# Token rows of an attention stage: three fp32r products of high and low parts in place of one fp32 product

## The diff under test

`p1_t` is replaced by `p1_hi` and `p1_lo` (fp32r), `st_x` by `st_hi` and `st_lo` (fp32r). ScalarE copies the turned probabilities out of PSUM as the high part, VectorE subtracts it from the same banks to make the low part, and `token_rows` sums three products: high by high, high by low, low by high. The old `st_x` stays, without its logit columns and at another address, for the transposes at the start. GpSimd fills `st_hi` and `st_lo` with zeros after the other constants; VectorE then writes the state rows' four high and four low parts, ahead of its copy of the turned expert rows (`en_t`) and of the first batch. The low parts lie where the routing tables come later. Two unused semaphores go too.

```diff
@@ -128,11 +128,12 @@
         st_t = a2r.new("st_t", [P, B * NP, 2 * NS])
         s1 = a2r.new("s1", [P, NI, H * NS])
         prob1 = a2r.new("prob1", [P, 2, NI, H * NS])
-        p1_t = a2r.new("p1_t", [P, NI, NG, P])
+        p1_hi = a2r.new("p1_hi", [P, NI, NG, P], F32R)
         prob2 = a2r.new("prob2", [P, NG, S])
         p2_t = a2r.new("p2_t", [P, NI, H * NS])
 
-        st_x = a3r.new("st_x", [P, B * NG, 4 * D + E])
+        st_x = Region(SLOTS + 16 * KB, 16 * KB).new("st_x", [P, B * NG, 4 * D])
+        st_hi = a3r.new("st_hi", [P, B * NG, 4 * D + E], F32R)
         sread_t = a3r.new("sread_t", [P, NP, B * NS])
         x_t = a4r.new("x_t", [P, 2, KD, P])
         strow = a4r.new("strow", [P, NST, DM])
@@ -148,6 +149,8 @@
         ones_r = a5r.new("ones_r", [P, P], F32R)
         oh_b = a5r.new("oh_b", [P, NT, P], F32R)
         oh_a = a5r.new("oh_a", [P, NT, MT + 1], F32R)
+        st_lo = Region(at["oh_b"][0], at["oh_b"][1]).new("st_lo", [P, B * NG, 4 * D + E], F32R)
+        p1_lo = Region(at["oh_a"][0], at["oh_a"][1]).new("p1_lo", [P, NI, NG, P], F32R)
         io_b = a5r.new("io_b", [P, P])
         io_a = a5r.new("io_a", [P, 48])
         io_m = a5r.new("io_m", [P, 48])
@@ -251,7 +252,8 @@
         exp1 = sem("exp1")
         sum1 = sem("sum1")
         pr1 = sem("pr1")
-        at_ps, at_sb = sem("at_ps"), sem("at_sb")
+        at_ps, at_hi, at_sb = sem("at_ps"), sem("at_hi"), sem("at_sb")
+        st_high = sem("st_high")
         xr_ps, xr_sb = sem("xr_ps"), sem("xr_sb")
         lg_sb = sem("lg_sb")
         max2 = sem("max2")
@@ -593,6 +595,13 @@
                 pool.iota(tokrow[32 * q:32 * q + 32, NX:NT], pattern=[[4 * T, NST]], base=S + q * T - 256,
                           channel_multiplier=1, allow_small_or_imprecise_dtypes=True).then_inc(consts, 1)
 
+            pool.wait_ge(consts, N_CONST)
+            for k, part in enumerate((st_hi, st_lo)):
+                if k:
+                    pool.wait_ge(consts, N_CONST + 1)
+                pool.memset(part[:, :, :].bitcast(F32), 0.0).then_inc(consts, 1)
+            pool.wait_ge(consts, N_CONST + 2)
+
             def settle():
 
                 pool.sem_inc(settled, 1)
@@ -793,6 +802,10 @@
                     s1_copy(b, 1)
                     hi_chunk0(b, par)
                 if old:
+                    for k in range(2):
+                        act.wait_ge(at_ps, 2 * (b - 1) + (k + 1))
+                        act.activation(p1_hi[:, 2 * k:2 * k + 2, :, :].rearrange("p i g s -> p (i g s)"),
+                                       bank[6 + k][:, :], ACT.Copy).then_inc(at_hi, 1)
 
                     act.wait_ge(sr_ps, b)
                     for q in range(2):
@@ -1139,8 +1152,10 @@
                     if i == 1:
                         pe.wait_ge(sr_sb, 2 * o + 2)
                     for g in range(NG):
-                        t = mm(row_banks(i)[:, g, 0:4 * D + E], p1_t[:, i, g, :],
-                               st_x[:, bass.ds(o * NG + g, 1), :].rearrange("p m n -> p (m n)"), True, True)
+                        for p_, x_ in ((p1_hi, st_hi), (p1_hi, st_lo), (p1_lo, st_hi)):
+                            t = mm(row_banks(i)[:, g, 0:4 * D + E], p_[:, i, g, :],
+                                   x_[:, bass.ds(o * NG + g, 1), :].rearrange("p m n -> p (m n)"),
+                                   p_ is p1_hi and x_ is st_hi, p_ is p1_lo)
                     t.then_inc(xr_ps, 1)
 
             def step(b, par):
@@ -1385,6 +1400,15 @@
             dve.reciprocal(en1["iv"][:, :], en1["iv"][:, :]).then_inc(prep_v, 1)
             dve.wait_ge(prep_v, 6)
             dve.tensor_scalar(emb_sb[:, :], emb_sb[:, :], en1["iv"][:, 0:1], None, ALU.mult).then_inc(prep_v, 1)
+            dve.wait_ge(consts, N_CONST + 2)
+            for q in range(4):
+                dve.tensor_copy(st_hi[32 * q:32 * q + 32, :, D * q:D * q + D],
+                                st_n[32 * q:32 * q + 32, :, :]).then_inc(st_high, 1)
+            for q in range(4):
+                dve.wait_ge(st_high, q + 1)
+                dve.tensor_tensor(st_lo[32 * q:32 * q + 32, :, D * q:D * q + D], st_n[32 * q:32 * q + 32, :, :],
+                                  st_hi[32 * q:32 * q + 32, :, D * q:D * q + D].bitcast(F32),
+                                  ALU.subtract)
             dve.wait_ge(prep_p, 5)
             dve.tensor_copy(en_t[:, :, :].rearrange("p k e -> p (k e)"), bank[7][:, 0:KD * E]).then_inc(prep_v, 1)
 
@@ -1449,11 +1473,13 @@
                     dve.tensor_scalar(sm2["bias2"][:, :], sm2["max2"][:, :], -SCALE, None, ALU.mult).then_inc(max2, 1)
                 if old:
                     for k in range(2):
-                        dve.wait_ge(at_ps, 2 * o + (k + 1))
+                        dve.wait_ge(at_hi, 2 * o + (k + 1))
                         if not fixed(o, 0):
                             dve.wait_ge(xr_ps, o * NI)
-                        dve.tensor_copy(p1_t[:, 2 * k:2 * k + 2, :, :].rearrange("p i g s -> p (i g s)"),
-                                        bank[6 + k][:, :]).then_inc(at_sb, 1)
+                        dve.tensor_tensor(p1_lo[:, 2 * k:2 * k + 2, :, :].rearrange("p i g s -> p (i g s)"),
+                                          bank[6 + k][:, :],
+                                          p1_hi[:, 2 * k:2 * k + 2, :, :].rearrange("p i g s -> p (i g s)").bitcast(F32),
+                                          ALU.subtract).then_inc(at_sb, 1)
 
                     dve.wait_ge(w_high, o + 1)
                     dve.tensor_tensor(w_lo[:, 0, bass.ds(o, 1), :, :].rearrange("p c a f -> p (c a f)"),
@@ -1477,8 +1503,11 @@
                     dve.tensor_copy(sumsq[:, bass.ds(o * NI, NI)], ss4[:, :]).then_inc(ssq_c, 1)
                 if fixed(b, 0):
                     dve.wait_ge(prep_p, 6)
-                    dve.tensor_copy(st_x[:, :, 4 * D:4 * D + E],
-                                    bank[6][:, 0:B * NG * E].rearrange("p (m e) -> p m e", e=E)).then_inc(prep_v, 1)
+                    tail = bank[6][:, 0:B * NG * E].rearrange("p (m e) -> p m e", e=E)
+                    dve.tensor_copy(st_hi[:, :, 4 * D:4 * D + E], tail).then_inc(st_high, 1)
+                    dve.wait_ge(st_high, 5)
+                    dve.tensor_tensor(st_lo[:, :, 4 * D:4 * D + E], tail, st_hi[:, :, 4 * D:4 * D + E].bitcast(F32),
+                                      ALU.subtract).then_inc(prep_v, 1)
 
             batches(dve, step)
 
```

More of the change, by code:

```diff
@@ L239, in build @@
         part_high = [sem(f"part_high{a}") for a in range(2)]
-        w_tmp = sem("w_tmp")
         w1_high = sem("w1_high")
-        w_pool = sem("w_pool")
         prep_v = sem("prep_v")
```

## The program it belongs to

```python
def _attn_ref(x, state):            # x (8, 8, 512, 64), state (8, 8, 32, 64)
    scores = scale * np.matmul(x, state.transpose(0, 1, 3, 2))
    a = softmax(scores)             # over the 32 state rows
    xread = np.matmul(a, state)     # the token rows
    scores2 = scale * np.matmul(state, x.transpose(0, 1, 3, 2))
    a2 = softmax(scores2)           # over the 512 tokens
    sread = np.matmul(a2, x)        # the state rows
    return np.concatenate([xread, sread], axis=2)

x = attention(x, state)             # 4608 rows of 512
x = moe(x)                          # logits = normalised x @ expert rows, one expert for each row
return gated_network(x)             # (silu(x @ wg) * (x @ wv)) @ wo
```

## Baseline

| what | us |
|---|---|
| median of 3 runs (1512.93 to 1515.19) | 1514.74 |
| the profiled execution, its own time | 1516.8 |
| span of that execution in the trace | 1515.2 |
| TensorE busy in the span | 1453.7 (96%) |
| attention stage, one batch in the steady part (from one `turn_prob2` to the next) | 16.8 |
| GpSimd's last constant written, and its next operation (line 617) | 8.30, 20.77 |
| ScalarE: one `row_copy`, 128x528 out of PSUM (line 771), mean | 0.614 |
| VectorE: high part subtracted from 128x512 in PSUM (line 1639), mean | 0.686 |

### Its profile

One profiled execution on the slowest core, in us unless ns is written; L12 is line 12 of the kernel. 1 busy time (PEld: TensorE's weight loads), 2 busy tenths in 40 slices (PEclk: granted clock), 3 DMA queues, 4 the chain that ended last, 5 costly groups with the idle time before them and its releaser, 6 DMA issues.

```text
span 1515.2 us, 25984 instructions
## 1 busy us (share of the span) xinstructions
PE 1453.7 (96%) x8094; PEld 1305.0 (86%) x8095; DVE 737.6 (49%) x1330; ACT 534.4 (35%) x935; POOL 214.5 (14%) x257
## 2 busy tenths in 40 slices
PE   8999999999979899997999999999999999999998
PEld 8888878887767778776998899899989988998996
DVE  4777743335464444413554455445445544553452
ACT  5554423234353344422322332332333223323322
POOL 3333222221212112004001100210120010000000
PEclk9999899999999999999999999999999999999999
DMA  5663664346474656314575475747466754756584
GB/s 112 161 175 95 223 214 142 136 140 210 167 270 169 211 197 230 114 64 139 198 295 201 175 259 198 284 165 290 174 231 225 298 197 161 260 203 257 218 317 139
DMA packets 116862, 299.75 MB, mean 198 GB/s; under 512 B 44680, under 2 KB 56456, under 8 KB 107536
## 3 DMA queue, kind: packets, MB, share of 16 engines
q1 hardware_dynamic: 92224, 232.04, 43.7%
q10 hardware_dynamic: 15504, 38.02, 6.5%
q0 software_dynamic: 9024, 28.32, 6.0%
HBM read 240.66 MB, written 57.67 MB: 197 GB/s over the span
## 4 chain that ended last, share of the span: by engine, by line
PE 77%; DVE 5%; ACT 5%; issue 4%; ACTq 4%; DMA 2%; DVEq 1%; POOL 1%; POOLq 0%
PE banks L1009 41%; PE banks L1311 32%; ACT w_hi L859 1%; DMA wst<-wsp 1%; PE banks L1227 1%; ACTq L359 1%; DVE w_lo L1606 1%; ACTq L358 1%; PE banks L1290 1%; ACTq L901 1%; DVE yrow L1601 1%; ACT pre_h L914 1%; PE banks L1216 1%; ACTq L360 1%; POOL prob L625 1%
## 5 line engine op out<-in xcount | busy, mean ns | idle before, releaser
L1311 PE MATMUL banks<-xo_hi,wst 128*128 128x384 f32 (+1 forms) x2016 | 489.8, 326 | 5.1 <-DVE xo_lo L1678 3.8
L1311 PEld LDWEIGHTS banks<-xo_hi,wst 128*128 128x128 f32 x2016 | 357.2, 189 | 6.0 <-issue 4.0
L1311 PE MATMUL banks<-xo_lo,wst 128*128 128x384 f32 (+1 forms) x1008 | 328.8, 326 | 0.0
L1009 PE MATMUL banks<-ost,ht_hi 128*128 128x512 f32 x816 | 252.6, 391 | 0.0
L1311 PEld LDWEIGHTS banks<-xo_lo,wst 128*128 128x128 f32 x1008 | 190.2, 189 | 0.2
L1009 PEld LDWEIGHTS banks<-ost,ht_hi 128*128 128x128 f32 x816 | 152.0, 188 | 30.6
L1009 PE MATMUL banks<-ost,ht_lo 128*128 128x512 f32 x408 | 158.9, 390 | 0.0
L1684 DVE TENSOR_TENSOR ht_lo<-hall,ht_hi 128x768 fp32r<-128x768 f32 (+1 forms) x72 | 65.8, 914 | 143.0 <-ACT ht_hi L960 142.8
L1009 PE MATMUL banks<-w_hi,hid_hi 128*128 (+1 forms) x296 | 118.2, 399 | 14.8 <-DVE hid_lo L1639 12.8
L701 POOL DMA_INDIRECT yg<-ys,pos_i x29 | 36.7, 1266 | 572.3 <-PE banks L1290 491.0
L1009 PE MATMUL banks<-w_lo,hid_hi 128*128 (+1 forms) x296 | 117.3, 396 | 0.0
(11 more groups left out here) (211 smaller groups left out, 2063.7 us busy)
## 6 DMA issues: line engine op xcount, KB each, us to landing
wst<-wsp SPq DMA_DIRECT2D x72, 1792.0 KB, 7.4
ost<-osp SPq DMA_DIRECT2D x72, 512.0 KB, 5.4
raw_a<-in_moe_w SPq DMA_DIRECT2D x48, 256.0 KB, 4.3
raw_b<-in_moe_w SPq DMA_DIRECT2D x48, 256.0 KB, 5.5
wsp<-pre_h ACTq DMA_DIRECT2D x24, 448.0 KB, 2.7
wsp<-pre ACTq DMA_DIRECT2D x24, 448.0 KB, 3.4
ys<-yrow ACTq DMA_DIRECT2D x37, 256.0 KB, 2.1
x_in<-in_x SPq DMA_DIRECT2D x32, 256.0 KB, 4.4
```

What stands on the lines that cost most here:

```text
L1009: return pe.matmul(o, lhs, rhs, start=start, stop=stop)
L1311: m = pe.matmul(bank[s0 + to][:, 0:n], wst[c % 3][:, kt, h, wop, :], x_[:, xop_, kt, 0:n], start=start and kt == 0 and h == 0 and x_ is xo_hi,
```

## Timing with the edit

New time over old: 1.0156, so slower.

The changed kernel took 1539.39 us (median of 6 runs, 1536.77 to 1541.94), the kernel before 1514.87 us in the same comparison: a ratio of 1.0156, with a 95% interval of 1.014 to 1.0172. That is 24.5 us more, outside the range of the prediction and nearly five times the forecast 5.2 us.

The account below looks back on a forecast made before the run. The prediction took the attention stage's chain of waits through TensorE, ScalarE, VectorE and GpSimd as the bound. Start 4.4, steady batches 1.0 and last batch -0.2 summed to +5.2, 1520 us, range 1516.5 to 1525.5.

Parts of the forecast that it names:

- the prediction's first sentence: Whole kernel: only the attention stage changes, so no time was put on the expert stage.
- The start: Before batch 0: GpSimd's fills, then VectorE's copies and subtractions to 23.5 us, delay the first `sm_max`; +4.4 us.
- a fall of TensorE's clock: Batch 0: TensorE idles some 3 us more; if its clock is lowered for that, some us come on top.
- The steady batches: Attention stage: later first tile against cheaper products, net 0.15 us a batch, seven times: +1 us.
- The longer way of the probabilities: Each batch: probabilities pass ScalarE (0.6), then VectorE (0.69), instead of one 0.65 copy; first tile starts about 0.45 us later.
- the first tile's saving: First tile of the token rows in each batch: 1.07 us becomes 0.75, 0.3 saved.
- the forecast saving of 0.2 us: Last batch of the attention stage: all four tiles lie on the path, about -0.2 us.
- The products: Token rows on TensorE: three fp32r products of 264 columns take about 0.37 us, against 0.535 for each fp32 product.
- The rival for a better outcome: Start and batches: subtractions at 0.70 us, shorter first tile wins 0.2 a batch; 1515.4 us; same 0.20, faster 0.07.

## Afterwards

### Why the prediction was wrong

The main cause of the measured 24.5 us is a wait for instructions in a stage that the change doesn't touch. VectorE runs the expert tiles in a loop of 367 instructions. The change gave VectorE nine more instructions ahead of that loop, so that the loop starts at place 482 of its instructions instead of 473. From then on each of the four jumps back to the loop's head cost 4.25 us from the branch to the first instruction, instead of 0.3: 16 us. With nine instructions that do nothing put into the kernel before, and no other edit, the time rose by 15.8 us (1515.28 to 1531.09); with the changed kernel's loop moved on by 119 instructions that are never run, 17.5 of the 24.5 us went (it took 1522.25 us, 7.0 over the kernel before). The instruction queue carried 72 packets where the waits occur, 52 and 53 where they don't, and in the changed kernel two of them start inside each wait.

The Trainium skill, "Runtime: NRT & Kernel Launch", section "Instruction fetch mechanics", states that an engine keeps only a small window of its instruction stream, refilled in order, and that a taken branch to a target outside the window has to wait for a fetch. The traces agree with that much: the same branch took 0.3 us or 4.25, by the loop's place alone. How large the window is and at which places the loop fits into it isn't shown by these runs; they show that place 473 and place 601 fit, and that place 482 doesn't.

The step that failed is the prediction's first sentence, that only the attention stage changes: it put the expert stage at nothing. The diff's arithmetic does lie in the attention stage, but it also lengthens the instruction streams of VectorE and three other engines ahead of later loops. In the profiled executions the expert stage grew by 17.2 us. The four waits make 16 of them; the rest is of the size by which this stage differs between kernels without the waits (476.2 to 478.7 us) or with them (493.5 to 495.1).

The start was sized right, with one part left out of the number. The prediction had VectorE's writes of the state's high and low parts end at 23.5 us and the first maximum of the scores 4.4 us later than before; it came at 23.83 instead of 19.39, 4.4 later. The prediction named a fall of TensorE's clock as an extra. It came: after 3.5 us of idling the granted clock was 0.53 over the next 7 us, 14 matmuls that only keep TensorE busy took 2.91 us instead of 1.73 and the 64 short products before them 3.19 instead of 2.04, and the first turn of the state's probabilities came 5.3 us late, not 4.4.

The steady batches were mis-sized. The prediction had a net 0.15 us a batch; it was 0.33, and 2.4 us over all seven batches instead of 1. The longer way of the probabilities (ScalarE, then VectorE) was sized well: TensorE starts the first tile 0.48 us later, forecast 0.45. But the first tile's saving was 0.12 us instead of 0.3: from its first product to its row copy it takes 1.10 us, 1.22 before. Six starts 0.12 us apart were counted as the tile's time; the second product starts 0.22 us after the first and not 0.12, and the last product's own 0.28 us comes on top. In the last batch the forecast saving of 0.2 us didn't come either: from the turn to the end of the last row copy it takes 6.2 us, 6.1 before.

The products did get cheaper, as forecast: starts 0.12 us apart, so 0.36 for three in place of 0.535 for one of fp32. It paid 0.12 us in a batch's first tile and nothing in tiles 1 to 3, which wait for the row copies and not for TensorE.

In the attention stage the terms are 5.2 us (first turn of the token probabilities at 40.26 instead of 35.06), 2.4 and 0.1, which add up to the 7.7 us by which the expert stage starts later; 17.2 us come in the expert stage. What follows the expert stage was 1.8 us shorter in the profiled executions (end of the span 23.1 us later, end of the experts 24.9). That needn't be the change's: this last stretch took 845.5 us in the kernel before with nine instructions that do nothing and 846.0 to 847.1 in the four kernels with the change, and 848.5 in the one profiled execution of the kernel before, so it is this one that stands apart. The rival for a better outcome, that the subtractions run at the copies' 0.70 us, fell: they took 1.22 us each.

### What to carry to other kernels

Instructions added to an engine's stream move every loop behind them, and a loop that just stays at hand may cease to: after any change, compare the time from a loop's back branch to its head on each engine, and the packets on the instruction queue, before looking for a cause in the arithmetic. Where the wait shows, instructions that are jumped over ahead of the loop can take it away: here 17.5 us came back, and the jump itself cost nothing that shows. And a product that gets cheaper in a place where the next engine's copies set the pace pays little (here 0.12 us a batch), while a longer way to its first operand is paid in every round.

### What the runs showed of the hardware

The wait at the back branch, 4.25 us, was not expected, nor that nine instructions more or less decide on it. It arises in one engine only: in the changed kernel VectorE waits at that loop, while TensorE and ScalarE, whose streams had grown too, go from the branch to the head in at most 0.3 us each time (ScalarE at 346.2 to 346.4).

VectorE's subtraction of two SBUF operands and GpSimd's product of two SBUF operands get into each other's way. With the state's subtractions moved beside such a product, one subtraction took 2.84 us that takes 1.22 alone, and the product 2.94 us that takes 1.91 alone: 1.6 and 1.0 us longer, the most of one operation of the other. The Trainium skill, "SBUF — State Buffer", section "Who interferes with whom", has these two share a read interface, on which the later one waits for the whole operation of the earlier; the trace agrees, with the two times above. In the changed kernel VectorE's scaling of the expert rows took 2.04 us beside GpSimd's fills, 0.47 before. That is another pair of operations, since a fill reads nothing, and no run here shows why it waits; it did no harm, as VectorE waited 3.60 us for the fills right after it.
